# Buffers of a dense layer laid out 512 columns apart instead of 392

**Profiler page.** The page is one execution under the profiler, slowest core; times in us unless marked ns, Lnnn a source line. Parts: engine busy times, 40 slices in busy tenths (PEclk is TensorE's granted clock), DMA queues, the critical chain, the costliest instruction groups (busy, mean ns, idle before and its releaser), DMA issues.

```text
span 1764.4 us, 28563 instructions
## 1 busy us (share of the span) xinstructions
PE 1713.2 (97%) x9518; PEld 1633.5 (93%) x9518; DVE 1076.2 (61%) x1993; ACT 829.4 (47%) x1768; POOL 13.3 (1%) x23
## 2 busy tenths in 40 slices
PE   8878899999989999999999999999999999999999
PEld 3777888788879999999999999999999999999999
DVE  3644389999945555555555555555555555555554
ACT  2222466778834444444444444444444444444444
POOL 0000000001100000000000000000000000000000
PEclk9988999999989999999999999999999999999999
DMA  7888768998631111111111111111111111111110
GB/s 245 264 256 260 242 185 236 300 309 246 183 102 42 46 42 42 46 55 47 56 46 42 42 42 46 55 53 50 46 42 42 42 49 51 59 43 46 42 42 15
DMA packets 163110, 180.65 MB, mean 102 GB/s; under 512 B 10722, under 2 KB 134556, under 8 KB 163068
## 3 DMA queue, kind: packets, MB, share of 16 engines
q1 hardware_dynamic: 163068, 180.12, 33.4%
HBM read 122.80 MB, written 57.28 MB: 102 GB/s over the span
## 4 chain that ended last, share of the span: by engine, by line
PE 91%; DMA 5%; DVE 2%; issue 1%; ACT 1%; SPq 1%; DVEq 0%; ACTq 0%
PE f_ps L583 10%; PE o_ps L598 10%; PE f_ps L584 10%; PE o_ps L599 10%; PE o_ps L597 10%; PE f_ps L585 10%; PE a_ps L516 4%; PE b_ps L548 4%; PE x_ps L523 3%; PE y_ps L578 3%; PE x_ps L524 3%; PE x_ps L525 3%; PE y_ps L577 3%; DMA spill<-sp_sb 2%; DMA xvb<-in_xv 1%; DMA bd<-Bs 1%
## 5 line engine op out<-in xcount | busy, mean ns | idle before, releaser
L856 DVE SCALAR_TENSOR_TENSOR gl<-f_ps,gh 128x392 fp32r<-128x392 f32 x1024 | 579.4, 566 | 532.7 <-ACT gh L716 527.9
L716 ACT ACTIVATE gh<-f_ps 128x392 fp32r<-128x392 f32 x1024 | 509.5, 498 | 679.7 <-PE f_ps L585 673.5
L583 PE MATMUL f_ps<-zh,w1h 128*128 128x392 f32 x1024 | 354.3, 346 | 1.9 <-DVE zl L848 1.9
L598 PE MATMUL o_ps<-gl,w2h 128*128 128x392 f32 x1024 | 351.5, 343 | 0.0
L599 PE MATMUL o_ps<-gh,w2l 128*128 128x392 f32 x1024 | 350.4, 342 | 0.0
L584 PE MATMUL f_ps<-zl,w1h 128*128 128x392 f32 x1024 | 350.3, 342 | 0.0
L597 PE MATMUL o_ps<-gh,w2h 128*128 128x392 f32 x1024 | 349.7, 342 | 0.1
L585 PE MATMUL f_ps<-zh,w1l 128*128 128x392 f32 x1024 | 347.9, 340 | 0.0
L583 PEld LDWEIGHTS f_ps<-zh,w1h 128*128 128x128 f32 x1024 | 193.3, 189 | 2.1 <-issue 2.1
L584 PEld LDWEIGHTS f_ps<-zl,w1h 128*128 128x128 f32 x1024 | 192.7, 188 | 0.0
L585 PEld LDWEIGHTS f_ps<-zh,w1l 128*128 128x128 f32 x1024 | 192.6, 188 | 0.0
(11 more groups left out here) (66 smaller groups left out, 1745.9 us busy)
## 6 DMA issues: line engine op xcount, KB each, us to landing
xvb<-in_xv SPq DMA_DIRECT2D x64, 392.0 KB
fm<-dft SPq DMA_DIRECT2D x91, 256.0 KB, 3.0
bd<-Bs SPq DMA_DIRECT2D x91, 256.0 KB, 3.5
pq<-bd SPq DMA_DIRECT2D x124, 182.0 KB
spill<-sp_sb SPq DMA_DIRECT2D x48, 288.0 KB, 5.4
A<-spill SPq DMA_DIRECT2D x36, 384.0 KB, 5.3
xgb<-in_xg SPq DMA_DIRECT2D x64, 196.0 KB, 3.4
out<-ob SPq DMA_DIRECT2D x64, 196.0 KB, 1.9
```

Source lines behind the costliest of these rows:

```text
L583: pe.matmul(ps, w1h[:, w], zh[:, b, :], start=True, stop=False)
L598: pe.matmul(ps, w2h[:, j, :], gl[:, q, :], start=False, stop=False)
L716: act.activation(gh[:, j % 4, :], f_ps[:, j % 4, 0:T], ACT.Relu).then_inc(gh_ready, 1)
L856: dve.scalar_tensor_tensor(gl[:, j % 4, :], f_ps[:, j % 4, 0:T], 0.0, gh[:, j % 4, :].bitcast(F32), ALU.max, ALU.subtract)\
```

**Timings so far.**

- median of 3 runs: 1765.71 us (1765.37 to 1766.15)
- the profiled execution: 1766.17 us, span 1764.4 us
- mean granted TensorE clock: 0.986
- busy share: TensorE, its weight loads, VectorE, ScalarE: 97%, 93%, 61%, 47%
- DMA, mean over the span: 102 GB/s
- chain that ended last: TensorE 91%, DMA 5%, VectorE 2%
- VectorE `gl`, 1024 times: 566 ns each, 532.7 us idle ahead of them
- ScalarE `gh`, 1024 times: 498 ns each, 679.7 us idle ahead of them

**Task.**

```python
def _attn_ref(x, v, pos_emb, w1, w2):          # B, S, D = 2, 12480, 128
    h_mlp = np.maximum(pos_emb @ w1, 0.0) @ w2
    h_filt = h_mlp * np.exp(-0.01 * np.arange(S))[:, None]
    u = x * v
    L = 2 * S
    Uf = np.fft.rfft(u, n=L, axis=1)
    Hf = np.fft.rfft(h_filt, n=L, axis=0)
    y = np.fft.irfft(Uf * Hf[None], n=L, axis=1)[:, :S, :]
    return x * y

def _moe_ref(x, w_in, w_out, alpha):           # 24960 tokens, 128 -> 2048 -> 128
    h = x @ w_in
    g = np.maximum(h, 0.0) + alpha * np.minimum(h, 0.0)
    return g @ w_out

def reference(**a):
    return _moe_ref(_attn_ref(...).reshape(B * S, D), w_in, w_out, alpha)
```

**Patch.** The buffers of the dense part that hold 392 columns of FP32 each get room for 512, so that consecutive buffers start 2,048 bytes apart in each partition and not 1,568. All instructions name the first 392 columns of their buffer, as before. 18 buffers grow by 480 bytes each, and what is allocated behind `xgb` (`mh`, `ml`, `pq`, `bb` and the listed ones) moves to later addresses.

```diff
@@ -41,6 +41,7 @@
 NCH = SP_ // 2 // CH
 GN = 4
 T = GN * ROWS
+TS = 512
 NG = N2 // GN
 FC = F // 128
 
@@ -115,17 +116,17 @@
             w1h = sb(c, "w1h", [128, F], F32R)
             w2h = sb(c, "w2h", [128, FC, D], F32R)
             d3 = sb(c, "d3", [K1, GN, 2, ROWS])
-            xgb = sb(c, "xgb", [128, 2, T])
+            xgb = sb(c, "xgb", [128, 2, TS])
             mh = sb(c, "mh", [128, D], F32R)
             ml = sb(c, "ml", [128, D], F32R)
             pq = sb(c, "pq", [K1, 2, 2, 2, 2, D])
             bb = sb(c, "bb", [K1, 2, 2, 2, 2, D])
-            zf = sb(c, "zf", [128, 2, T])
-            zh = sb(c, "zh", [128, 2, T], F32R)
-            zl = sb(c, "zl", [128, 2, T], F32R)
-            gh = sb(c, "gh", [128, 4, T], F32R)
-            gl = sb(c, "gl", [128, 4, T], F32R)
-            ob = sb(c, "ob", [128, 2, T])
+            zf = sb(c, "zf", [128, 2, TS])
+            zh = sb(c, "zh", [128, 2, TS], F32R)
+            zl = sb(c, "zl", [128, 2, TS], F32R)
+            gh = sb(c, "gh", [128, 4, TS], F32R)
+            gl = sb(c, "gl", [128, 4, TS], F32R)
+            ob = sb(c, "ob", [128, 2, TS])
             f_ps = pb(c, "f_ps", [128, 4, 512])
             o_ps = pb(c, "o_ps", [128, 2, 512])
             y_ps = pb(c, "y_ps", [128, 512])
@@ -384,7 +385,7 @@
 
             def load_gate(g, b):
 
-                sp.dma_start(xgb[:, b, :], xg[:, g, b, :]).then_inc(xg_loaded[b], 16)
+                sp.dma_start(xgb[:, b, 0:T], xg[:, g, b, :]).then_inc(xg_loaded[b], 16)
 
 
             for k in range(K1):
@@ -429,7 +430,7 @@
 
             def store_tile(g, b):
                 sp.wait_ge(o_evac, g * 2 + (b + 1))
-                sp.dma_start(out[:, g, b, :], ob[:, b, :]).then_inc(o_stored[b], 16)
+                sp.dma_start(out[:, g, b, :], ob[:, b, 0:T]).then_inc(o_stored[b], 16)
 
             for b in range(2):
                 load_tile(0, b)
@@ -580,23 +581,23 @@
 
             def hidden(b, j):
                 ps, w = f_ps[:, j % 4, 0:T], slice(j * 128, (j + 1) * 128)
-                pe.matmul(ps, w1h[:, w], zh[:, b, :], start=True, stop=False)
-                pe.matmul(ps, w1h[:, w], zl[:, b, :], start=False, stop=False)
-                pe.matmul(ps, w1l[:, w], zh[:, b, :], start=False, stop=True).then_inc(f_ready, 1)
+                pe.matmul(ps, w1h[:, w], zh[:, b, 0:T], start=True, stop=False)
+                pe.matmul(ps, w1h[:, w], zl[:, b, 0:T], start=False, stop=False)
+                pe.matmul(ps, w1l[:, w], zh[:, b, 0:T], start=False, stop=True).then_inc(f_ready, 1)
 
             def linear_part(b):
                 ps = o_ps[:, b, 0:T]
-                pe.matmul(ps, mh[:, :], zh[:, b, :], start=True, stop=False)
-                pe.matmul(ps, mh[:, :], zl[:, b, :], start=False, stop=False)
-                pe.matmul(ps, ml[:, :], zh[:, b, :], start=False, stop=False)
+                pe.matmul(ps, mh[:, :], zh[:, b, 0:T], start=True, stop=False)
+                pe.matmul(ps, mh[:, :], zl[:, b, 0:T], start=False, stop=False)
+                pe.matmul(ps, ml[:, :], zh[:, b, 0:T], start=False, stop=False)
 
             def back(g, b, j):
 
                 pe.wait_ge(gl_ready, g * (2 * FC) + (b * FC + j + 1))
                 ps, q = o_ps[:, b, 0:T], j % 4
-                pe.matmul(ps, w2h[:, j, :], gh[:, q, :], start=False, stop=False)
-                pe.matmul(ps, w2h[:, j, :], gl[:, q, :], start=False, stop=False)
-                mm = pe.matmul(ps, w2l[:, j, :], gh[:, q, :], start=False, stop=(j == FC - 1))
+                pe.matmul(ps, w2h[:, j, :], gh[:, q, 0:T], start=False, stop=False)
+                pe.matmul(ps, w2h[:, j, :], gl[:, q, 0:T], start=False, stop=False)
+                mm = pe.matmul(ps, w2l[:, j, :], gh[:, q, 0:T], start=False, stop=(j == FC - 1))
                 if j == FC - 1:
                     mm.then_inc(o_ready, 1)
 
@@ -713,11 +714,11 @@
             def relu(g, b, j):
 
                 act.wait_ge(f_ready, g * (2 * FC) + (b * FC + j + 1))
-                act.activation(gh[:, j % 4, :], f_ps[:, j % 4, 0:T], ACT.Relu).then_inc(gh_ready, 1)
+                act.activation(gh[:, j % 4, 0:T], f_ps[:, j % 4, 0:T], ACT.Relu).then_inc(gh_ready, 1)
 
             def z_high(g, b):
                 act.wait_ge(zf_ready, g * 2 + (b + 1))
-                act.activation(zh[:, b, :], zf[:, b, :], ACT.Copy).then_inc(zh_ready, 1)
+                act.activation(zh[:, b, 0:T], zf[:, b, 0:T], ACT.Copy).then_inc(zh_ready, 1)
 
             def group(g):
                 for b in range(2):
@@ -730,7 +731,7 @@
                         relu(g + b, 1 - b, 1)
                     act.wait_ge(o_ready, g * 2 + (b + 1))
                     act.wait_ge(o_stored[b], moved(g))
-                    act.activation(ob[:, b, :], o_ps[:, b, 0:T], ACT.Copy).then_inc(o_evac, 1)
+                    act.activation(ob[:, b, 0:T], o_ps[:, b, 0:T], ACT.Copy).then_inc(o_evac, 1)
 
             z_high(0, 0)
             relu(0, 0, 0)
@@ -841,11 +842,11 @@
             def gate(g, b):
                 dve.wait_ge(conv_ready, g * 2 + (b + 1))
                 dve.wait_ge(xg_loaded[b], g * 16 + 16)
-                dve.tensor_tensor(zf[:, b, :], y_ps[:, 0:T], xgb[:, b, :], ALU.mult).then_inc(zf_ready, 1)
+                dve.tensor_tensor(zf[:, b, 0:T], y_ps[:, 0:T], xgb[:, b, 0:T], ALU.mult).then_inc(zf_ready, 1)
 
             def z_low(g, b):
                 dve.wait_ge(zh_ready, g * 2 + (b + 1))
-                dve.tensor_tensor(zl[:, b, :], zf[:, b, :], zh[:, b, :].bitcast(F32), ALU.subtract)\
+                dve.tensor_tensor(zl[:, b, 0:T], zf[:, b, 0:T], zh[:, b, 0:T].bitcast(F32), ALU.subtract)\
                    .then_inc(z_ready, 1)
 
             def group(g):
@@ -853,8 +854,8 @@
                     for j in range(FC):
                         dve.wait_ge(gh_ready, g * (2 * FC) + (b * FC + j + 1))
 
-                        dve.scalar_tensor_tensor(gl[:, j % 4, :], f_ps[:, j % 4, 0:T], 0.0,
-                                                 gh[:, j % 4, :].bitcast(F32), ALU.max, ALU.subtract)\
+                        dve.scalar_tensor_tensor(gl[:, j % 4, 0:T], f_ps[:, j % 4, 0:T], 0.0,
+                                                 gh[:, j % 4, 0:T].bitcast(F32), ALU.max, ALU.subtract)\
                            .then_inc(gl_ready, 1)
                         if j == 1 and not (at(g, NG - 1) and b):
                             pairs(g + b, 1 - b)
```

**Effect.** Faster: a run takes 0.87% less time than it did.

With 512 columns of room the kernel takes 1750.29 us (median of 5 runs, 1748.64 to 1755.91) against 1765.71 us (5 runs, 1764.47 to 1770.82); the ratio is 0.9913 with a 95% interval of 0.9895 to 0.9932. It is faster by 0.87%, about 15.4 us, and the forecast was no change. The profiled execution took 1748.64 us.

A forecast was written before the change was run, and what follows sets the result against it. The prediction took TensorE's own pace to bound the dense part, and with it the end. Removed and added time were both zero, so 1765.7 + 0 = 1765.7 us, range 1761 to 1769.

The forecast's parts named there:

- TensorE alone bounds the dense part: Dense part, 540 us to the end: TensorE's weight loads wait once, 0.4 us; small speed changes on VectorE or ScalarE disappear.
- The starts show no rhythm of two or four, so alignment costs nothing: Dense matmuls: chunks reading gh and gl from four different starts take 1.08, 1.08 and 2.15 us for two; no alignment term.
- The term for alignment: Dense matmuls: moving the buffer starts to 2,048-byte steps removes 0 us and adds 0 us; within 0.2% had chance 0.74.
- way to faster: Dense part: 2 ns less on each of 6,336 matmuls, about 13 us, to 1753 us; faster by over 0.2% had 0.14.
- Buffers at the same place collide with the other engines and slow TensorE: Dense part: 2 ns more on each of 6,336 matmuls, to about 1778 us; slower by over 0.2% had 0.12.

**Why the prediction was wrong.**

**The main cause of the outcome.** The kernel became faster because the moving operands of the dense matmuls all came to lie at the same place modulo 256 bytes. With starts spread in steps of 32 bytes a dense matmul followed the last after 179.34 ns on the mean, with one common place after 176.65 ns; over 64 tiles this made 16.1 us of the dense part, 1249.0 to 1232.9 us. Two kernels in which TensorE reads constant copies, and which differ only in the spacing of these copies, with everything that ScalarE and VectorE touch unmoved, ran at 178.78 ns (392 columns apart) and 175.72 ns (512 apart).

**TensorE alone bounds the dense part: right.** In the changed kernel it waited for data once, for 0.5 us, as before (0.4 us), its busy share was full, and VectorE's and ScalarE's instructions kept their lengths (566 and 499 ns).

**"The starts show no rhythm of two or four, so alignment costs nothing": this step failed.** It took the distance of whole chunks (six matmuls), 1.08, 1.08 and 2.15 us for two, printed to 10 ns. At 1 ns these four chunks take 1,076, 1,084, 1,079 and 1,066 ns and the next four 1,077, 1,085, 1,079 and 1,066: a rhythm of four, 18 ns wide, which the sum of two chunks and the rounding hid. Even printed to 10 ns, the chunks just behind took 1.07, 1.09, 1.08 and 1.06 us. In the changed kernel the chunks take 1,060 ns each. A chunk also averages over six matmuls that read four buffers; single matmuls show the rhythm more plainly: the first matmul of chunks 8 to 11 of the other tile of the group was followed after 183, 177, 179 and 172 ns, and again so in chunks 12 to 15. Moreover, the argument only compared spread starts with spread starts. That chunks with different mixtures take about the same time does not say what a chunk with no mixture takes.

**The term for alignment, put at 0 us: it was 15.4 us.** The prediction had the right size in hand as its way to faster. The stage before the dense part runs matmuls of 384 columns, with rows of 1,536 bytes (six times 256) and all starts at one place, 173.7 ns apart. Scaled with 8 more columns at 2.4 GHz (3.3 ns) this is 177.0 ns, and the changed kernel measured 176.65. The prediction made 13 us and 1753 us of that, and then gave it little weight because of the rhythm that it did not see. The comparison of the two stages was the better evidence: it set equal starts against spread ones.

**"Buffers at the same place collide with the other engines and slow TensorE": did not happen.** All buffers, those of VectorE and ScalarE too, came to one place modulo 256 (modulo 2,048 `xgb` lies 1,024 bytes off the others, so the premise did not hold to the letter), and TensorE went faster. With ScalarE's and VectorE's buffers left at 392 columns and TensorE reading constant copies 512 columns apart, the gain was all there (1747.03 us, ratio 0.9883, 0.9841 to 0.9924). The Trainium skill says in "SBUF — State Buffer", section "SBUF: two separate sides", that TensorE has ports of its own and waits there for no other engine; by that rule the places of the other engines' buffers cannot matter, and the trace agrees: 175.72 ns with them at 392.

**What counts is the place modulo 256 bytes, one for all, and where it lies against the weights.** With 400 columns of room (1,600 bytes, every start a multiple of 64) a matmul took 178.52 ns, with 448 (1,792 bytes, seven times 256) 176.65 ns, exactly as with 512. With the four tensors 512 columns apart inside but displaced by 64, 64 and 128 bytes against each other it took 177.92 ns. With all of them 128 bytes further and the weights unmoved it took 177.73 ns; with the weights moved by 128 bytes as well, and the operands at the same addresses, 176.65 ns and, matmul by matmul, the distances of the changed kernel. With all of them 192 bytes further and the weights unmoved, 175.67 ns. So there are two effects: one common place against several (2.1 ns between the mean of four common places, one of them read with constant copies, and the same four mixed), and which common place, seen from the weights (up to 2.1 ns, 175.67 to 177.73).

**What stays open.** The runs show that TensorE's pace depends on the places of the moving operands and on how these lie against the weights. Why was not shown; that the read of the moving operand and the load of weights beside it get in each other's way is an inference. Common places in steps of 32 bytes were not tried, nor buffers a multiple of 128 and not of 256 bytes apart, nor a layout in which high and low weights share one place. Whether the common place 128 is as fast with real data as with constants was not measured.

**What to carry to other kernels.**

Where TensorE is the bound and streams many small buffers, here FP32R data with new weights for every matmul, let them be a multiple of 256 bytes apart, all operands of successive matmuls at the same place modulo 256, and try two or three common places against the weights: here the layout was worth 0.9%, and 192 bytes of room ahead of the operands took another 6.4 us from the dense part (1232.9 to 1226.5 us). When a trace is asked whether an address matters, compare single matmuls at the finest resolution and against a stage with the other layout; sums and rounding can hide it, and a full busy share hides it altogether.

**What the runs showed of the hardware that was not expected.**

- Distances of matmuls with nothing to wait for are not constant: 172 to 188 ns in the kernel before for the same 392 columns at the same granted clock of 1.00, repeated to within 1 ns from group to group in chunks 8 to 15, and changed by moving addresses alone.
- None of the layouts brought the mean below 175.67 ns. The Trainium skill, in "TensorE: Matmul & The Clock Gate", section "Wait — 56ns, not 53.3ns?", gives columns divided by 2.4 GHz plus about 2.5 ns for back-to-back matmuls; an estimate by that page is 165.8 ns for 392 columns. The measured distances here, with FP32R data and new weights for every matmul, stay 10 to 14 ns above it on the mean, and the measurement decides.
- In the changed kernel the three matmuls of a chunk into `f_ps` and the three into `o_ps` have different distances (173, 177, 178 and 176, 176, 180 ns) though the places are the same. They change roles for chunks 3 and 4, behind the three extra matmuls of the linear part, so something seems to be carried along from matmul to matmul; what it is was not found.
